# Attention scores as plain fp32 matmuls of the loaded q and k, in a kernel of local attention and two feed-forward layers

### What does this kernel compute?

```python
# batch 2, heads 8, seq 768, head_dim 64; n_sink 4, window 128
scores = (1 / sqrt(64)) * q @ k.T
keep = (pos_k < n_sink) | ((0 <= pos_q - pos_k) & (pos_q - pos_k < window))
a = softmax(where(keep, scores, -1e9))
x = (a @ v) laid out as (1536 tokens, 512)
h = x @ w_in;  x = (h * clip(h + 3, 0, 6) / 6) @ w_out        # d_ff 2048
h = x @ w_in2; x = (h * sigmoid(1.702 * h)) @ w_out2          # d_ff 2048
```

### Which lines change?

The tiles `high` and `low`, the rounding and the subtraction that fill them and their semaphores are removed, on ScalarE, VectorE and GpSimd. The scores are made by one plain fp32 matmul for each head and block, straight from the loaded tile, in place of three fp32r matmuls. TensorE waits for the load instead of the split. The load of pair n into its buffer, which waited for the split of pair n-2, now waits for the scores of pair n-2. The declarations that are dropped are left out below.

```diff
         denominator = attn("denominator", [P, 2, 2, 2], F32)
         inverse = place("inverse", [P, 2, 2, P], F32, at_inverse)
 
-        def keys(split, b, h, lo, hi):
-            return split[b][h * DH:(h + 1) * DH, lo:hi]
-
-        def queries(split, b, h, i):
-            return split[b][h * DH:(h + 1) * DH, KC + i * P:KC + (i + 1) * P]
+        def keys(b, h, lo, hi):
+            return raw[b][h * DH:(h + 1) * DH, lo:hi]
+
+        def queries(b, h, i):
+            return raw[b][h * DH:(h + 1) * DH, KC + i * P:KC + (i + 1) * P]
 
         psum = ctx.enter_context(nc.psum_tensor("psum", [P, 8, BANK], F32))
...
@@ -376,10 +368,8 @@
         def _(sp):
             def load_pair(it, b):
                 n = 2 * it + b
-                if due(4 * n - 6):
-                    sp.wait_ge(qk_split, 4 * n - 6)
-                if isinstance(n, int) and n == 2:
-                    sp.wait_ge(first_split, 2)
+                if due(n - 1):
+                    sp.wait_ge(scores_ready, 2 * NB * (n - 1))
                 sp.dma_start(raw[b][:, :], qk[b, bass.ds(it, 1), :, :].rearrange("a d s -> (a d) s")
                              ).then_inc(raw_loaded[b], 16)
 
@@ -490,11 +480,6 @@
                     for b in range(2):
                         pool.memset(sink_values[b][:, :], 0.0).then_inc(sinks_cleared, 1)
 
-            for i, (at, end) in enumerate(((FIRST, KC), (KC + FIRST, QK))):
-                pool.wait_ge(rest_rounded, i + 1)
-                pool.tensor_tensor(low[0][:, at:end], raw[0][:, at:end], high[0][:, at:end].bitcast(F32), ALU.subtract
-                                   ).then_inc(qk_split, 1)
-
             def widen(it, k):
                 g = groups(it, k)
                 pool.wait_ge(inverted, g + 1)
@@ -504,23 +489,6 @@
                 pool.tensor_copy(inverse[:, group_slot(k), :, :].rearrange("p k (h d) -> p (k h) d", h=2),
                                  denominator[:, group_slot(k), :, :].rearrange("p k h -> p (k h)").unsqueeze(2)
                                  .to_broadcast([P, 4, DH])).then_inc(widened, 1)
-
-            def split_next_pair(it, k):
-                b, i = PAIR(k), BLOCK(k)
-                n = 2 * it + b
-                if i == 5 or (isinstance(n, int) and n == 2 * HEAD_PAIRS - 1):
-                    return
-                if i == 0:
-                    pool.wait_ge(raw_loaded[1 - b], 16 * it + 16)
-                    if due(n):
-                        pool.wait_ge(scores_ready, 2 * NB * n)
-                    pool.sem_inc(round_begun, 1)
-                    pool.tensor_copy(high[1 - b][:, :], raw[1 - b][:, :]).then_inc(qk_rounded, 1)
-                else:
-                    part = slice((i - 1) * (QK // 4), i * (QK // 4))
-                    pool.wait_ge(qk_rounded, n + 1)
-                    pool.tensor_tensor(low[1 - b][:, part], raw[1 - b][:, part], high[1 - b][:, part].bitcast(F32),
-                                       ALU.subtract).then_inc(qk_split, 1)
 
             def up_sums_first(n):
                 raw_n = up_raw[:, n % 2, :, :]
@@ -573,7 +541,7 @@
                 else:
                     up_sums_second(2)
 
-            unrolled([once_a_group(D_LAG, widen), (0, split_next_pair)], first_weights)
+            unrolled([once_a_group(D_LAG, widen)], first_weights)
             widen(HEAD_PAIRS, -2)
 
             for n in range(2, MADE):
@@ -585,13 +553,6 @@
 
         @block.scalar
         def _(act):
-            for i, at in enumerate((0, KC)):
-                act.wait_ge(first_loaded[i], 16)
-                act.activation(high[0][:, at:at + FIRST], raw[0][:, at:at + FIRST], ACT.Copy).then_inc(first_rounded, 1)
-            for i, (at, end) in enumerate(((FIRST, KC), (KC + FIRST, QK))):
-                act.wait_ge(rest_loaded[i], 16)
-                act.activation(high[0][:, at:end], raw[0][:, at:end], ACT.Copy).then_inc(rest_rounded, 1)
-
             def exps(it, k, h):
                 act.wait_ge(masked, 2 * steps(it, k) + h + 1)
                 tile = probs[:, ring(k), 0:WIDTH[BLOCK(k)], h]
@@ -741,12 +702,6 @@
             for i in range(2):
                 dve.memset(sides_at(i, 0, P), 0.0).then_inc(sides_cleared, 1)
             dve.memset(one_half[:, :], 0.5).then_inc(half_ready, 1)
-            for i, at in enumerate((0, KC)):
-                part = slice(at, at + FIRST)
-                dve.wait_ge(first_rounded, i + 1)
-                dve.tensor_tensor(low[0][:, part], raw[0][:, part], high[0][:, part].bitcast(F32), ALU.subtract
-                                  ).then_inc(first_split, 1)
-
             def mask(h, it, k):
                 i = BLOCK(k)
                 if isinstance(it, int) and it == 0 and k < NB and h == 0:
@@ -951,22 +906,22 @@
         def _(pe):
             def scores(it, k):
                 b, i = PAIR(k), BLOCK(k)
-                in_first = isinstance(it, int) and it == 0 and k < NB
-                if in_first and i == 0:
-                    pe.wait_ge(first_split, 2)
-                if i == (2 if in_first else 0):
-                    pe.wait_ge(qk_split, 4 * (2 * it + k // NB) + 2)
+                if isinstance(it, int) and it == 0 and k < NB:
+                    if i == 0:
+                        pe.wait_ge(first_loaded[0], 16)
+                        pe.wait_ge(first_loaded[1], 16)
+                    elif i == 2:
+                        pe.wait_ge(rest_loaded[0], 16)
+                        pe.wait_ge(rest_loaded[1], 16)
+                elif i == 0:
+                    pe.wait_ge(raw_loaded[b], 16 * (it + b))
                 free = 2 * (steps(it, k) - 1)
                 if due(free):
                     pe.wait_ge(masked, free)
-                terms = ((high, high), (high, low), (low, high))
-                for first, n_keys, column in RUNS[i]:
-                    for t, (q_part, k_part) in enumerate(terms):
-                        for h in range(2):
-                            last = pe.matmul(scores_at(k, h, column, column + n_keys), queries(q_part, b, h, i),
-                                             keys(k_part, b, h, first, first + n_keys), start=t == 0, stop=t == 2)
-                            if t == 2:
-                                last.then_inc(scores_ready, 1)
+                (first, n_keys, column), = RUNS[i]
+                for h in range(2):
+                    pe.matmul(scores_at(k, h, column, column + n_keys), queries(b, h, i), keys(b, h, first, first + n_keys),
+                              start=True, stop=True).then_inc(scores_ready, 1)
 
             def transposes(it, k):
                 if isinstance(it, int) and steps(it, k) == 0:
```

More of the change, by code:

```diff
@@ L178, in local_sink_attention_and_two_ffns @@
         raw = [attn(f"raw{b}", [P, QK], F32) for b in range(2)]
-        high = [attn(f"high{b}", [P, QK], F32R) for b in range(2)]
-        low = [attn(f"low{b}", [P, QK], F32R) for b in range(2)]
         values = [attn(f"values{b}", [P, NB, P], F32) for b in range(2)]
@@ L221, in local_sink_attention_and_two_ffns @@
         rest_loaded = [sem(f"rest_loaded{i}") for i in range(2)]
-        first_rounded = sem("first_rounded")
-        rest_rounded = sem("rest_rounded")
-        first_split = sem("first_split")
         raw_loaded = [sem(f"raw_loaded{b}") for b in range(2)]
@@ L238, in local_sink_attention_and_two_ffns @@
         setup = sem("setup")
-        qk_rounded = sem("qk_rounded")
-        qk_split = sem("qk_split")
         scores_ready = sem("scores_ready")
@@ L251, in local_sink_attention_and_two_ffns @@
         widen_begun = sem("widen_begun")
-        round_begun = sem("round_begun")
         transposed = sem("transposed")
```

### Where does the old version spend its time?

The page is one execution under the profiler, slowest core; times in us unless marked ns, Lnnn a source line. Parts: engine busy times, 40 slices in busy tenths (PEclk is TensorE's granted clock), DMA queues, the critical chain, the costliest instruction groups (busy, mean ns, idle before and its releaser), DMA issues.

```text
span 613.6 us, 11380 instructions
## 1 busy us (share of the span) xinstructions
PE 595.6 (97%) x4192; PEld 534.7 (87%) x4192; DVE 414.2 (68%) x815; ACT 275.9 (45%) x591; POOL 207.2 (34%) x213
## 2 busy tenths in 40 slices
PE   5999888999999999999999999999999999999997
PEld 4888777988989899999989898989999898989896
DVE  4879877768998545575455887789845557554533
ACT  6778765464644323243232774646432225232322
POOL 7699852578960000000000698796000000000000
PEclk9999989999999999999999999999999999999999
DMA  7624162286895544545354366869556536366501
GB/s 259 218 81 116 66 255 79 95 283 235 297 386 198 178 184 156 204 141 219 129 227 157 123 232 263 277 238 331 212 210 204 226 129 230 122 210 217 198 41 69
DMA packets 16152, 118.05 MB, mean 192 GB/s; under 512 B 1840, under 2 KB 2160, under 8 KB 9968
## 3 DMA queue, kind: packets, MB, share of 16 engines
q1 hardware_dynamic: 16112, 117.55, 53.2%
HBM read 85.03 MB, written 32.51 MB: 192 GB/s over the span
## 4 chain that ended last, share of the span: by engine, by line
PE 83%; DVE 6%; POOL 4%; issue 4%; ACT 2%; DMA 1%; DVEq 0%; SPq 0%; ACTq 0%; POOLq 0%
PE psum L1038 12%; PE psum L1040 12%; PE psum L1039 12%; PE psum L1081 7%; PE psum L1080 7%; PE psum L1082 7%; PE psum L1075 6%; PE psum L1076 6%; PE psum L1077 6%; PE psum L966 2%; PE psum L1009 2%; PE psum L979 2%; POOL up_split L544 2%; POOL low L522 1%; DVE gated L913 1%
## 5 line engine op out<-in xcount | busy, mean ns | idle before, releaser
L1038 PE MATMUL psum<-x_split,up_split 128*128 128x256 f32 x672 | 190.9, 284 | 0.5 <-POOL up_split L544 0.4
L1040 PE MATMUL psum<-x_split,up_split 128*128 128x256 f32 x672 | 190.1, 283 | 0.0
L1039 PE MATMUL psum<-x_split,up_split 128*128 128x256 f32 x672 | 190.1, 283 | 0.0
L1038 PEld LDWEIGHTS psum<-x_split,up_split 128*128 128x128 f32 x672 | 128.7, 192 | 4.9 <-POOL up_split L544 2.8
L1039 PEld LDWEIGHTS psum<-x_split,up_split 128*128 128x128 f32 x672 | 128.8, 192 | 1.6
L1040 PEld LDWEIGHTS psum<-x_split,up_split 128*128 128x128 f32 x672 | 128.7, 192 | 0.0
L544 POOL TENSOR_TENSOR up_split<-up_raw,up_split 128x512 fp32r<-128x512 f32 (+1 forms) x32 | 38.6, 1224 | 191.1 <-ACT up_split L638 191.1
L895 DVE TENSOR_TENSOR hidden<-psum,hidden 128x512 f32<-128x512 f32 x48 | 32.9, 686 | 77.7 <-PE psum L1040 77.7
L700 ACT ACTIVATE gated<-hidden,one_half 128x512 f32<-128x512 f32 x48 | 32.4, 716 | 100.1 <-DVE hidden L906 100.1
L1075 PE MATMUL psum<-gated_split,down_split 128*128 128x512 f32 x192 | 75.0, 391 | 0.0
L1080 PE MATMUL psum<-down_split,gated_split 128*128 128x512 f32 x192 | 75.0, 391 | 0.0
(11 more groups left out here) (87 smaller groups left out, 988.6 us busy)
## 6 DMA issues: line engine op xcount, KB each, us to landing
up_split<-kept_up SPq DMA_DIRECT2D x32, 1792.0 KB, 7.3
kept_up<-up_split SPq DMA_DIRECT2D x16, 1792.0 KB, 6.7
up_raw<-w SPq DMA_DIRECT2D x16, 512.0 KB, 8.5
down_raw<-w SPq DMA_DIRECT2D x16, 512.0 KB, 9.2
raw<-qk SPq DMA_DIRECT2D x7, 776.0 KB, 4.6
values<-v_keys SPq DMA_DIRECT2D x8, 384.0 KB
out<-y_stage SPq DMA_DIRECT2D x12, 256.0 KB, 8.6
raw<-qk SPq DMA_DIRECT2D x1, 264.0 KB, 3.3
```

The lines of the kernel that those rows point to most:

```text
L1038: pe.matmul(product_at(q), w_high, x_high, start=d == 0, stop=False)
L1039: pe.matmul(product_at(q), w_high, x_low, start=False, stop=False)
L1040: last = pe.matmul(product_at(q), w_low, x_high, start=False, stop=d == 1)
```

### How fast was the old version?

| what | before |
|---|---|
| time, median of 3 runs | 614.54 us |
| the profiled execution's own span | 613.6 us |
| TensorE busy (matmul) | 595.6 us, 97% |
| VectorE busy | 414.2 us, 68% |
| ScalarE busy | 275.9 us, 45% |
| GpSimd busy | 207.2 us, 34% |
| chain that ended last: TensorE, VectorE, GpSimd, issue | 83%, 6%, 4%, 4% |

### What did the forecast say?

Four engines share attention, whose end sets the start of the TensorE-bound feed-forward part. Terms 2 - 2 - 4.5 = -4.5 us on 614.5 give 610 us, range 602 to 618 in 8 cases of 10.

### Faster or slower?

Change in run time: -0.35%.

The changed kernel takes 612.26 us, the median of 18 runs (611.37 to 612.85), beside 614.26 us for the kernel before in 18 runs of its own (612.96 to 617.71). The ratio is 0.9965, with a 95% interval of 0.9955 to 0.9976: 2 us faster, where 4.5 us had been forecast, inside the stated range.

What follows compares the result with a forecast made beforehand.

Steps and rivals of the forecast that it cites:

- The start: Start of attention: without GpSimd's subtraction the third block's scores can start at about 6 us, not 8.26; 2 us saved.
- TensorE's price: Attention's scores on TensorE: plain fp32 takes 0.96 us a group, about 0.05 worse, 1 us in 24 groups; 2 allowed.
- The waits for GpSimd: Later in attention: GpSimd's subtraction is 8.7 us of the chain over 175 us; half taken as won, 4.5 us.
- The way in which it would have been slower: Scores on TensorE: without overlap of the two heads' matmuls, 1.92 us a group against 0.91, 632 us; slower given 0.18.
- The loads: Later loads of q and k get a whole pair of time, some 12 us, and should not be waited for.

### Why was the prediction right in direction and twice too large?

Attention is 24 groups of two query blocks, counted from 0 by the start of their scores. The kernel took 612.26 us after the change and 614.26 before, where 610 had been forecast. The kernel before was traced twice, in spans of 613.6 and 611.0 us; in the first trace TensorE's granted clock falls to 0.50 for 3.4 us, in the second it does not. Of the forecast's three terms one was nearly right, one somewhat short and one three times too large; the stated range of 602 to 618 us was wide enough to hold that.

**The start.** The forecast was 2 us from dropping the first pair's split, since the third block's scores waited for GpSimd until 8.26 us. They start at 5.71: 2.5 us, a little more than said. This is the main cause of the measured 2.0 us. With the first pair alone split again as before, the changed kernel took 614.19 us in place of 612.26, so all of the gain goes. What the forecast did not see is that this gain can be lost again through the clock. With plain fp32 for the first pair alone, and GpSimd's splits of the other pairs kept, the kernel took 615.75 us. GpSimd, which works in order, had the second pair's split in front of the first inverses; in the trace TensorE stood idle for 2.14 us and its granted clock then was 0.50, the 1.2 GHz level, for 3.4 us. Eight of the twelve executions had a mean granted clock of 0.994 to 0.997 and took 614.76 to 618.06 us; the four at 1.000 took 612.54 to 612.93, so they kept most of the gain. The whole change takes that wait away, and all its 18 executions ran at 1.000.

**TensorE's price.** The forecast took the plain fp32 matmuls to cost 0.96 us a group from the pace of the products with v, 1 us in all, and allowed 2. A group of two 260-key blocks takes 1.08 us against 0.91, and one of 128 and 256 keys 0.85 against 0.88, so 16 x 0.17 - 8 x 0.03 = 2.5 us. The heads do overlap as forecast: the trace has two records for each plain matmul, the records of the two heads start together, and the four pairs of a group start 0.22 us apart (260 columns twice at 2.4 GHz are 0.217). What the forecast left out is the ends, about 0.1 us before the second pair and after the last, which the group of three terms has as well: 4 x 0.22 + 0.2 is 1.08 us, and 6 x 0.12 + 0.2 is 0.91. In a version in which TensorE sets nearly every group, going back to three terms saved 2.05 us (606.42 to 604.37, and 2.3 by their ratios to the kernel before), and in the changed kernel 1.4 us (612.26 to 610.88, and 1.2 by the ratios). Part of the price may have been hidden there behind other engines, or part of the saving lost to the clock: three of those six executions had a low stretch, and the other three took 610.51 us in the median, 1.75 less. The Trainium skill, "FP8 and Floating Point Precision", section "TensorE Precision Notes", gives four passes through the array for true fp32. By that page a matmul of 260 columns is an estimated 0.433 us at 2.4 GHz, and the traces, with two records of 0.22 us, agree.

**The waits for GpSimd.** The forecast took half of the 8.7 us of GpSimd's subtraction on the chain as won, 4.5 us. This is the term that was mis-sized most. In both traces of the kernel before, TensorE itself waited for that subtraction three times from 13 us on, 1.4 us in all. From group 3 to group 23, at full pace in both, the changed kernel needs 77.53 us and the kernel before, in its second trace, 76.96: 0.57 us more. The dearer matmuls of these 20 groups are 13 x 0.17 - 7 x 0.03 = 2.0 us if all of it is paid, so the lifted waits are worth some 1.4 us, and the relief of GpSimd does not pay for the dearer matmuls. With every pair but the first changed, the kernel took 614.19 us beside 613.70: no gain. A share of the chain by line says where the chain passes, not what falls away with the line; here VectorE, ScalarE and TensorE stood right behind, with periods of 3.8 us before and after.

The 2.5 us of the start less the 0.57 of the rest come near the measured 2.0. The forecast's 4.5 had the start nearly right and the rest at +2.5.

**The rest in the second half.** There the groups took up to 5.4 us and the change did nothing for them. VectorE's two-input subtractions of x take 0.42 us alone and 1.3 to 1.5 us beside a GpSimd instruction, and TensorE waits for the `x_all` behind them. Holding GpSimd's work back to the next `x_all` took the changed kernel from 612.26 to 608.42 us; giving the subtractions and differences to GpSimd, to 606.42. The move of the subtractions alone gave 608.67 us, and the same move in the kernel before 614.60 us beside 613.70, nothing: there it stood in front of the next pair's split, TensorE waited 1.65 us for that, and ten of eleven executions had a stretch at low clock. So the change is worth more than its own 2 us: it frees the engine that the next step needs.

**The way in which it would have been slower.** The forecast named heads that do not overlap, at 0.48 us a matmul and 632 us. They do overlap. With the overlap taken away a group took 1.94 us, as priced, and the kernel 630.11 us. But in the execution traced, of 633.79 us, some 7.3 us were TensorE at half pace until some 27 us, so the nearness of 632 is in part luck.

**The loads.** It was said that the later loads of q and k would not be waited for. TensorE's waits for the load of q and k are at the start alone, 3.5 us once.

**What stays open.** The trace after and the second one before differ by 0.8 us, and the medians by 2.0. The second trace before is of one of the shortest executions, with full pace early, while the trace after reached full pace late, at group 2; the first trace before, without its fall, ends 1.85 us behind. That the rise comes as a rule later in the one kernel or the other is not shown: two traces of the one and one of the other are too few. That a wait of TensorE brings the fall of its clock is read from the traces, and no run tests it by itself. The falls do not belong to the three terms alone: with GpSimd's splits kept as work for nobody beside plain fp32 scores, five of eleven executions had one. And they are not what parts the medians: of 53 executions of the kernel before timed beside the experiments, 47 had a mean granted clock of 0.999 or 1.000, and their median is 613.74 us, still 1.5 above the changed kernel's.

### What carries over to other kernels?

When work leaves an engine that works in order, look at what queued behind it, not at its share of the chain: here what counted was that nothing was left on GpSimd in front of the first inverses, and the 8.7 us on the chain held 1.4 us of TensorE's waits. Price a plain fp32 matmul by the spacing of its records in that very arrangement and add the ends of the group; four matmuls of 260 columns on two row halves cost four slots of 0.22 us and 0.2 at the ends. Sort the executions of a variant by their granted clock before calling a median a loss. And when GpSimd comes free, look first at VectorE instructions with two SBUF inputs that last three times as long as their shortest: moving those, or moving GpSimd's work past them, gave 5.8 and 3.8 us (5.2 and 3.1 by the ratios to the kernel before timed beside them) where the change itself gave 2.0.

### What did the runs show of the hardware that was not expected?

- VectorE's subtraction of 128x256 elements with both inputs in SBUF takes 0.42 us alone, and 1.49 to 1.50 us when a GpSimd instruction of 1.48 us starts before it; it ends 0.3 us after that one. One added wait that kept the two apart was worth 3.8 us (3.1 by the ratios to the kernel before).
- The kernel's time depends on when TensorE reaches full pace, read from the spacing of its records (the granted clock reads 1.00 in these first stretches already). In two traces of one kernel that point lies a group apart, 1.00 us; and a stretch of some 3.4 us at granted clock 0.50 is in one of these traces and not in the other, and cost 1.5 us. All four traces with such a stretch in attention have a wait of TensorE shortly ahead of it, of 1.49, 1.60, 1.65 and 2.14 us, and the fall comes at most 1.6 us behind its end; waits of 1.50, 1.57, 1.57 and 2.29 us in four other traces brought none. The Trainium skill, "TensorE: Matmul & The Clock Gate", section "What's actually happening", says that the level rises and falls with how busy the array has been and that the moment varies from run to run; the traces agree on the second; on the first, the waits ahead of all four falls fit, and the four waits without a fall and the kernel of the next point do not show it.
- A plain fp32 kernel that kept TensorE busy from 3.43 us on, with both heads in the same rows, stayed at half pace until some 27 us in its one trace. Why it rose so late, when other traces show full pace from between 8 and 13 us, no run here tells.
